# A two-row middle chunk made 128 rows high, and the first loads of a fused attention and MLP kernel reordered

### What does this kernel compute?

```python
# attention: 4 batches, 8 heads, 576 tokens, 64 wide
scores = scale * q @ k.T        # heads 0-3: mask of a local window of 32; heads 4-7: strided mask
attn = softmax(where(mask, scores, -1e9)) @ v
x = attn, heads side by side    # (4, 576, 512)
# first block
u = x + (x^T @ U @ V)^T         # U: 576 x 32, V: 32 x 576
x = u + relu(u @ w_ch1) @ w_ch2 # 512 -> 2048 -> 512
# second block
u = x + real(fft(fft(x, axis=1), axis=2))
un = (u - mean(u)) / sqrt(var(u) + 1e-6)
out = u + relu(un @ w_ch1') @ w_ch2'
```

### What was edited?

The matmuls of `even_part` for chunk 2 use all 128 rows of `yc` and `dcc` instead of two; VectorE clears chunk 2 of both `yc` buffers once, and ScalarE and TensorE wait for that in the first batch. The first keys are issued by ScalarE's queue, ahead of the constants, and the masks by the sync queue in the place of the first keys. The masks and the constants get semaphores of their own: VectorE waits for the masks alone, and TensorE waits for the identity at the first transpose. The idle matmuls ahead of the first scores are eight.

```diff
-WARM = 12
+WARM = 8
 ...
-                sp.dma_start(k_sb[0][0][:, :, 0:kc], k_loc[0, :, :, 0:kc]).then_inc(s_first, 16)
+                sp.dma_start(masks_sb[:], masks).then_inc(s_const, 16)
 ...
             def y_high(b, c):
                 act.wait_ge(s_tok, 5 * b + c + 1)
+                if b == 0 and c == 2:
+                    act.wait_ge(s_zero, 3)
 ...
-            nc.scalar.dma_start(masks_sb[:], masks).then_inc(s_const, 16)
-            nc.scalar.dma_start(consts[:], eye).then_inc(s_const, 16)
+            first_keys = QCUT + STRIDE
+            nc.scalar.dma_start(k_sb[0][0][:, :, 0:first_keys], k_loc[0, :, :, 0:first_keys]).then_inc(s_first, 16)
+            nc.scalar.dma_start(consts[:], eye).then_inc(s_eye, 16)
 ...
-            dve.wait_ge(s_const, 32)
+            dve.wait_ge(s_const, 16)
 ...
                     nc.vector.memset(x2[TT:TT + 1, GROUPS, :], 0.0).then_inc(s_zero, 1)
+                    for i in range(2):
+                        nc.vector.memset(yc[i][:, 2, :].bitcast(f32), 0.0).then_inc(s_zero, 1)
 ...
             def probs_turned(m, mb):
                 if g:
                     pe.wait_ge(s_pt_sb, g)
+                else:
+                    pe.wait_ge(s_eye, 16)
 ...
             pe.wait_ge(s_prep, 4)
-            pe.wait_ge(s_const, 32)
 ...
             def even_part(b, t):
                 if b == 0 and t == 0:
                     pe.wait_ge(s_clow, 1)
+                    pe.wait_ge(s_zero, 3)
 ...
                 for c in (0, 2, 1):
                     parts = ((0, 0), (0, 1), (1, 0)) if c < 2 else ((0, 0), (1, 0))
-                    k, odd = COS_ROWS[c], c % 2
+                    odd = c % 2
                     for i, j in parts:
-                        ins = mm(dst[0:rows, MH * odd:MH * odd + MH], yc[i][0:k, c, pk], dcc[j][0:k, c, 0:MH],
+                        ins = mm(dst[0:rows, MH * odd:MH * odd + MH], yc[i][:, c, pk], dcc[j][:, c, 0:MH],
                                  start=(c < 2 and i + j == 0), stop=(c > 0 and i == 1))
```

More of the change, by code:

```diff
@@ L214, in program @@
         s_const, s_const2 = sem("s_const"), sem("s_const2")
-        s_prep = sem("s_prep")
+        s_prep, s_eye = sem("s_prep"), sem("s_eye")
         s_first, s_warm = sem("s_first"), sem("s_warm")
```

### What did one profiled run look like?

How to read it: one execution, slowest core, us unless ns; L and a number is a source line. 1 busy time by engine, 2 the same in 40 slices (tenths; PEclk the granted TensorE clock), 3 DMA queues, 4 the chain that set the end, 5 groups by cost and what they waited for, 6 DMA issues and landing times. The chain is left out here.

```text
span 985.8 us, 14714 instructions
## 1 busy us (share of the span) xinstructions
PE 977.3 (99%) x5664; PEld 870.1 (88%) x5665; DVE 427.7 (43%) x1218; ACT 304.2 (31%) x724; POOL 74.7 (8%) x102
## 2 busy tenths in 40 slices
PE   9999999999999999999999999999999999999998
PEld 6777899999999999989899889999999999999997
DVE  5888752222224333545738736635223522221221
ACT  6888641221123212122324422313112311111110
POOL 0011000000000000303303204211000000000000
PEclk9999999999999999999999999999999999999999
DMA  9960032202306520422606703332234412211200
GB/s 261 282 167 12 10 99 80 80 1 80 123 5 199 172 64 33 144 76 70 235 1 226 239 1 126 125 104 96 81 139 137 149 36 96 97 36 61 96 33 32
DMA packets 67222, 101.15 MB, mean 103 GB/s; under 512 B 27185, under 2 KB 34833, under 8 KB 67154
## 3 DMA queue, kind: packets, MB, share of 16 engines
q1 hardware_dynamic: 63666, 90.46, 28.4%
q0 software_dynamic: 3200, 9.45, 3.3%
q10 hardware_dynamic: 288, 0.31, 0.1%
HBM read 67.17 MB, written 33.03 MB: 102 GB/s over the span
## 5 line engine op out<-in xcount | busy, mean ns | idle before, releaser
L830 DVE SCALAR_TENSOR_TENSOR hl<-pair_bank,hh 128x384 fp32r<-128x384 f32 x192 | 106.9, 557 | 508.8 <-ACT hh L576 508.8
L576 ACT ACTIVATE hh<-pair_bank 128x384 fp32r<-128x384 f32 x192 | 94.2, 491 | 608.1 <-PE pair_bank L1204 608.1
L1202 PE MATMUL pair_bank<-uh,w1h 128*128 128x384 f32 x768 | 260.6, 339 | 0.0
L1204 PE MATMUL pair_bank<-uh,w1l 128*128 128x384 f32 x768 | 259.0, 337 | 0.0
L1203 PE MATMUL pair_bank<-ul,w1h 128*128 128x384 f32 x768 | 258.0, 336 | 0.0
L1226 PE MATMUL bank<-w2h,hl 128*128 128x512 f32 x576 | 227.7, 395 | 0.0
L1224 PE MATMUL bank<-w2h,hh 128*128 128x512 f32 x576 | 227.2, 394 | 0.0
L1225 PE MATMUL bank<-w2l,hh 128*128 128x512 f32 x576 | 226.9, 394 | 0.0
L1202 PEld LDWEIGHTS pair_bank<-uh,w1h 128*128 128x128 f32 x768 | 144.4, 188 | 8.1 <-issue 0.8
L1203 PEld LDWEIGHTS pair_bank<-ul,w1h 128*128 128x128 f32 x768 | 144.3, 188 | 7.0
L1204 PEld LDWEIGHTS pair_bank<-uh,w1l 128*128 128x128 f32 x768 | 144.1, 188 | 0.0
(11 more groups left out here) (111 smaller groups left out, 785.3 us busy)
## 6 DMA issues: line engine op xcount, KB each, us to landing
wraw<-w SPq DMA_DIRECT2D x64, 256.0 KB, 3.5
half<-res SPq DMA_DIRECT2D x36, 256.0 KB, 2.1
res<-half SPq DMA_DIRECT2D x12, 768.0 KB, 5.5
u_in<-un_t SPq DMA_DIRECT2D x12, 768.0 KB, 4.5
u_t<-acts SPq DMA_DIRECT2D x4, 1152.0 KB, 5.0
u_in<-u_t SPq DMA_DIRECT2D x6, 768.0 KB, 5.8
mixed<-res SPq DMA_DIRECT2D x18, 256.0 KB, 2.1
x<-mixed POOLq DMA_DIRECT2D x24, 192.0 KB, 5.2
```

The costliest lines, as they stand in the source:

```text
L576: nc.scalar.activation(hh[:, s % 2, :], hid_bank[s % 2][:, 0:GT], ACT.Relu).then_inc(s_hh, 1)
L830: nc.vector.scalar_tensor_tensor(hl[:, s % 2, :], hid_bank[s % 2][:, 0:GT], 0.0, hh[:, s % 2, :].bitcast(f32), ALU.max, ALU.subtract).then ...
L1202: mm(dst, w1h[:, f, c, :], uh[i][:, c, :], start=(c == 0), stop=False)
L1204: ins = mm(dst, w1l[:, f, c, :], uh[i][:, c, :], start=False, stop=(c == CT - 1))
```

### How long did it take before?

| what | value |
|---|---|
| median of 3 runs | 987.96 us (987.26 to 988.25) |
| profiled execution | 987.61 us, span 985.8 us |
| TensorE matmul busy | 977.3 us, 99% |
| VectorE busy | 427.7 us, 43% |
| ScalarE busy | 304.2 us, 31% |
| GpSimd busy | 74.7 us, 8% |
| granted TensorE clock | 1.00 of full speed |
| DMA moved | 101.15 MB |

### What did the forecast say?

The prediction took TensorE to bound the kernel, busy 99% of the span. From 987.96 us it took 3.6 us for the cosine calls and 0.2 us for the start, giving 984.2 us, in 983.2 to 986.0 us.

### What happened to the run time?

Run time stayed within half a per cent, down by 0.32%.

The kernel took 984.25 us (median of 8 runs, 983.45 to 986.25) against 987.74 us before (8 runs, 986.54 to 988.25). The ratio is 0.9968, with a 95% interval of 0.9957 to 0.9979: 3.5 us less. The profiled execution took 983.45 us.

The account below looks back on a forecast made before the run.

Parts of the forecast that it names:

- TensorE's stream sets the end: Whole kernel: TensorE is busy 99% of the span, so a change counts by what it takes out of TensorE's stream.
- The cost of a call was read from start-to-start distances, beside the odd part as a yardstick: Cosine calls: eight matmuls take 0.95 us against 0.65 us at the odd part's pace, 0.30 us left over.
- The excess belongs to the change of height: Twelve cosine calls: two-row matmuls between 128-row ones cause the excess; equal height takes out 12 x 0.30 = 3.6 us.
- the change of output columns: Cosine calls, rival: the excess lies in changing output column ranges within an accumulation, which stays; 988.2 us, within 0.2% at 0.12.
- Extra rows cost nothing: Cosine matmuls: columns and not rows set a matmul's time, so 128 rows instead of two add nothing.
- The start is worth 0.2 us, because the first values land at about the same time: Kernel start: scores could come up to 1 us sooner, but waiting for the first values leaves 0.2 us.
- The way to the other side: Whole change: column-range excess stays, earlier start meets the same value load, waits and clears cost tenths; 988.2 us, within 0.2% at 0.12.

### Why was the prediction right?

The main cause: in the kernel before, each of the twelve cosine calls put two matmuls of two rows between matmuls of 128 rows, and every change between the heights held up TensorE's stream by about 0.144 us (a step is the time from one matmul's start to the next one's; the cost shows in the steps). Making all eight matmuls 128 rows high shortened a call from 0.945 to 0.656 us, 12 x 0.289 = 3.5 us in all. With this part of the change alone the kernel took 984.65 us against 988.08 us, 3.4 us less (ratio 0.9965, interval 0.9953 to 0.9978); the whole change took 984.25 us against 987.74 us.

**TensorE's stream sets the end.** Right. It was busy 99% of the span, with waits of 4.4 us in all, and the span fell by 4.2 us when its busy time fell by 4.3 us.

**The cost of a call was read from start-to-start distances, beside the odd part as a yardstick.** Right: 0.95 us for eight against 0.49 us for six matmuls of the same columns gave 0.30 us of excess a call, and 0.29 us went. The durations alone would have misled. By form in the kernel before (count, busy us, mean ns):

```profile
L1291 PE MATMUL bank<-dcc,yc 128*96 128x130 f32 x48 | 6.9, 253 | 0.0
L1291 PE MATMUL bank<-dcc,yc 2*96 2x130 f32 x16 | 3.1, 271 | 0.0
```

The difference of 18 ns over 24 two-row matmuls makes 0.4 us, an eighth of what there was.

**The excess belongs to the change of height.** The prediction inferred this from a comparison with the odd part, and its "can only come from" said more than the traces before allowed, for it names a rival itself, the change of output columns. It is now shown: the kernel before with the two low matmuls standing apart, so that the height changes four times instead of twice with the same work, took 991.34 us, 3.3 us more than before, and its calls took 1.233 us each. Neither a slow two-row matmul nor the change of output columns can do that. With 64 rows instead of 128 the kernel took 988.47 us, as with two (ratio 1.0006, 0.9996 to 1.0015).

The Trainium skill, TensorEngine Tiling (Array Packing), Key Properties, says that "Changing tiling mode (not just tile) drains the TensorE", and lists row tilings of 128, 64 and 32 rows under Tiling Modes. The traces fit that for rows: 2 and 64 rows beside 128 cost 0.144 us a change. The page gives no time for the drain. Matmuls of 96 and 97 rows stand beside those of 128 in the token transform at 130 to 139 ns a step, and the first 128-row step behind them takes 232 ns, where 231 ns is the median of its kind, so they don't change anything. Nor do 72 rows in the attention of the kernel before:

```profile
34.80 0.70 PE L1097 MATMUL bank<-v_str,probs_t 72*72 72x65 f32 x8
35.34 0.39 PE L1107 MATMUL bank<-consts,xn_str 126*128 126x126 f32 x2
```

The step from the last 72-row matmul to the first of 126 rows is 65 ns like those before it, and the next is 114 ns, as usual there. The line thus lies between 64 and 72 rows.

The page lists column widths as modes as well. Here the traces show both outcomes. Six matmuls with two output columns stand among 128-column ones at 127 to 132 ns a step with no longer step on either side (177 ns behind them, where 174 ns is usual). But where the attention goes from 128 output columns to 32 at the same number of rows, the step is longer, by about as much as at a change of height:

```profile
25.08 0.33 PE L1107 MATMUL bank<-consts,xn_loc 96*128 96x96 f32 x2
25.34 0.64 PE L1123 MATMUL bank<-xn_loc,u_loc_sb 96*32 96x256 f32 x8
```

The step between the two transposes is 88 ns and the one from the second to the 32-column matmul 176 ns; the same passage takes 201 instead of 113 ns at 126 rows and 156 instead of 68 ns at 72 rows. Why the two-column matmuls go free isn't shown.

**Extra rows cost nothing.** Right: in the kernel after a 128-row matmul of 130 columns steps at 81 to 89 ns, rows of zeros or not (61 ns from the first to the second of a call, before and after alike). The two clears took 0.30 us each on VectorE, 40 us ahead of their use.

**The start is worth 0.2 us, because the first values land at about the same time.** The mechanism was right: the scores start 1.34 us earlier in the trace after, then TensorE waits 0.69 us for the rest of the keys (a wait that the prediction didn't name) and 0.23 us for the values, and keeps 0.40 us. The size was probably too small: with the new start alone the kernel took 987.03 us against 988.08 us, 1.05 us less by the medians, with an interval of 0.2 to 1.9 us. Two things were missed. The values land some 0.4 us earlier, at 11.7 and 11.6 us in the two traces of the new start against 12.1 us. And the estimate took the one trace of before as typical. In three further traces with the old start the values' first matmul came at 12.44, 12.59 and 12.93 us and not at 12.16; with the new start it came at 11.76 and 11.63 us. Against the mean of four, 12.53 us, the new start is worth 0.8 us there. The spread comes from TensorE's pace: the steps of its idle matmuls halve from 0.43 to 0.21 us at about 3.9 us in the traces of before and of the whole change, but only after 5 us in the other four. A late rise delays the chain of scores, masks and transposes, which set the moment with the old start. With the new start alone the rise was as late, and TensorE still came to the values at 11.63 us, as they landed; in the trace of the whole change it waited 0.23 us for them.

**Why the whole change didn't measure 0.8 us more than the height alone.** The two ratios, 0.9968 and 0.9965, are equal within their intervals. Part of it is noise of TensorE's clock, it seems: three of the eight runs of the whole change had a mean granted clock of 0.998 and took 985.01 to 986.25 us, the five at 1.000 took 983.45 to 984.57 us. Among the runs at 1.000 alone the medians are 983.71 us with the whole change and 984.45 us (four runs) with the height alone, 0.7 us apart, about what the start should give; so few runs can't prove it. Where a run at 0.998 may lose its time is seen in the trace of the kernel with the low matmuls apart, which was one of them; the three themselves left no trace. Busy time by stretch, with the granted clock as the first number behind POOL:

```profile
423.00:425.50 2.50, 1.07 (x7) 1.03 (x7) 1.42 (x3) 0.16 (x1) 0.00 (x0) 0.96 0.00 0
425.50:429.00 3.50, 3.50 (x14) 3.50 (x13) 0.00 (x0) 0.21 (x1) 0.00 (x0) 0.54 0.00 0
429.00:434.00 5.00, 5.00 (x31) 4.31 (x30) 1.76 (x4) 1.39 (x4) 0.00 (x0) 1.00 0.00 0
```

and its timeline there:

```profile
424.47 0.67 PE L1274 MATMUL bank<-dcs,eo 96*128 96x290 f32 x3 [1.43 <-DVE eo L903]
424.98 0.34 PE L1202 MATMUL pair_bank<-uh,w1h 128*128 128x384 f32 x1
...
425.67 0.53 PE L1202 MATMUL pair_bank<-uh,w1h 128*128 128x384 f32 x1
425.99 0.53 PE L1203 MATMUL pair_bank<-ul,w1h 128*128 128x384 f32 x1
```

TensorE waited 1.43 us for VectorE's folding of the first batch, and 1 us after it went on, its clock fell from 2.4 to 1.2 GHz for about 3 us: steps of 0.32 us instead of 0.17 us, 1.5 us lost. The same wait stood in the trace before (1.42 us) with the clock at 1.00 throughout. It is longer than any other wait of TensorE in these kernels, and the clock stayed at 1.00 behind it in five of the six traces. Whether taking that wait away would end these runs wasn't tried. This stretch also changes what a lead from the start is worth, since VectorE and not TensorE sets when it goes on: the matmuls behind the wait started at 424.44 us in the trace before and at 423.71 us with the whole change, but at 424.23 us with the new start alone, so that of a lead of 0.53 us only 0.21 us was left.

**The way to the other side** was that the excess belonged to the change of output columns and stayed. It didn't: height alone, with the columns as they were, removed it.

### What carries over to other kernels?

Look for short matmuls of 64 rows or fewer between full-height ones, and read the cost from the start-to-start steps of the stream, not from the durations. Each change of height cost 0.144 us here; padding such an operand with rows of zeros up to full height cost nothing measurable, and where padding isn't possible, keeping two low matmuls side by side costs half of what they cost standing apart. Such changes are left in this kernel: the trace after has 88 steps between 64 rows and more in the attention, and the step from a 96-row transpose into a 64-row score matmul takes 176 ns there, where 88 ns is usual. The score matmuls start in pairs 7 ns apart, which full height might undo; what there is to gain wasn't tried. An earlier first load is worth only what the next loads behind it allow, and a single trace of the first microseconds is a poor baseline: here the same start differed by 0.8 us between traces.

### What did the runs show of the hardware that was not expected?

The cost of a height change falls on two steps: about 91 ns on the step into the new height and 53 ns on the step behind it. Where a low matmul comes right behind the first of a call, whose step is 61 ns otherwise, the step is 153 ns: the same 92 ns more. The change from 128 to 32 output columns costs 88 ns on the step into it, with the number of rows unchanged.

TensorE's pace in the first microseconds differs between runs of the same start. The twelve idle matmuls took 4.06 us in the trace before and 4.75, 4.84 and 5.04 us in three others with the same start, for their steps halve at about 3.9 us in the first and after 5 us in the others, though TensorE had the same work from 1.2 us on. With the new start alone the first eight score matmuls took 1.17 us instead of the usual 0.68 us. The granted-clock column reads 1.00 there, so the clock can't be read from it at the very start; the idle matmuls' own steps, 0.43 us at first and 0.21 us later, tell more.
